# Inverse softmax denominators spread by transfers through memory, and the scaling moved to GpSimd

### What is the reference?

```
q_bits = einsum(q, proj) > 0 ; k_bits = einsum(k, proj) > 0     # 6 bits: 64 buckets
mask   = q_bucket[:, None] == k_bucket[None, :]
scores = where(mask, 0.125 * q @ k.T, -1e9)
attn   = exp(scores - max); attn = attn / (sum(attn) + 1e-9)
x      = attn @ v          # heads side by side: x is (2, 768, 512), read by the next layer
```

### Which lines change?

For all pairs but the last, the three transposes per half and VectorE's scaling go away. SyncE sends each half's 384 inverse denominators to a row in memory, waits for that, and loads the row back, repeated over the head's 64 partitions. These eight transfers per pair are placed among the operand copies and loads of the same queue. GpSimd drops its widening for these pairs and multiplies the summed output by the spread rows, with a step for each half, in its own sequence. VectorE's reciprocal waits for the send of the half before in the same place instead of the widening. The bank of the weights' ring is free again with the low part's subtraction in every step. The last pair keeps the old way. SyncE's first turn of the loop is unrolled.

```diff
--- before.py
+++ after.py
@@ -140,6 +140,8 @@
 
 
         inv_wide = raw[:, 1, 2 * BANK - S:2 * BANK].rearrange("p (c t n) -> p c t n", c=2, t=HT)
+        inv_rows = raw[:, 1, 2 * BANK - S:2 * BANK].rearrange("p (c n) -> p c n", c=2)
+        inv_dram = nc.dram_tensor("inv_scratch", (4, HALF), F32).ap()
         gx_flat = gx[:].rearrange("p b n -> p (b n)")
         out_of_bucket = gx_flat[:, 0:S]
         bucket_sum = gx_flat[:, S:S + 2 * P].rearrange("p (c n) -> p c n", c=2)
@@ -221,6 +223,8 @@
         den_done = sem("den_done")
         inv_done = sem("inv_done")
         widened = sem("widened")
+        inv_sent = [sem(f"inv_sent{c}") for c in range(2)]
+        inv_spread = [sem(f"inv_spread{c}") for c in range(2)]
         shifted = sem("shifted")
         x_summed = sem("x_summed")
         x_parts = sem("x_parts")
@@ -310,10 +314,6 @@
                  6: ("bucket", 0), 8: ("bucket", 1), 9: ("bucket", 2)}
 
 
-        INVERSE_AT = {0: (0, 0), 1: (0, 1), 2: (0, 2), 5: (1, 0), 6: (1, 1), 7: (1, 2)}
-        INVERSE_READ = (3, 8)
-
-
         BUCKET_COLS = [[(0, 0, BANK)], [(0, BANK, S), (1, 0, S - BANK)], [(1, S - BANK, S)]]
 
 
@@ -335,10 +335,8 @@
 
             return 1 + 6 * pair + 3 * c + t + 1
 
-        def released(p, kind, i, first=False):
-
-            if kind == "weights" and i in INVERSE_AT and not first:
-                return x_parts, parts_of_x(p - 1, *INVERSE_AT[i])
+        def released(p, kind, i):
+
             return {"weights": (pt_lo, NS * p + i + 1), "prep": (prep_lo, 4 * (p + 1) + i + 1),
                     "bits": (bits_done, 2 * (p + 1) + i + 1), "bucket": (bucket_done, 3 * p + i + 1)}[kind]
 
@@ -348,7 +346,7 @@
             while k >= 0 and not has(USES[k], first, last):
                 k -= len(RING)
             if k >= 0:
-                return released(p, *USES[k], first)
+                return released(p, *USES[k])
             if first:
                 return prep_lo, 4 + (4, 2, 3)[k % len(RING)]
             while not has(USES[k], False, end):
@@ -407,17 +405,39 @@
                         (qk[h][64:128, KLB, :], out_of_bucket[rows, :])):
                     move(dst, src).then_inc(masks_moved[h], 16)
 
+            def send_inverse(p, h, c):
+
+                sp.wait_ge(inv_done, 4 * p + 2 * h + c + 1)
+                wait(sp, inv_spread[c], 32 * p + 16 * h - 16)
+                sp.dma_start(inv_dram[2 * h + c].rearrange("(t p) -> p t", p=P),
+                             inv_denom[:, c, :], allow_slow_non_contiguous=True).then_inc(inv_sent[c], 16)
+
+            def spread_inverse(p, h, c):
+
+                if h == 0 and c == 1:
+                    wait(sp, x_parts, parts_of_x(p - 1, c, 2))
+                sp.wait_ge(inv_sent[c], 32 * p + 16 * h + 16)
+                if h == 0 and c == 0:
+                    wait(sp, x_parts, parts_of_x(p - 1, c, 2))
+                sp.dma_start(inv_rows[64 * h:64 * h + 64, c, :],
+                             inv_dram[2 * h + c].unsqueeze(0).to_broadcast([64, HALF])).then_inc(inv_spread[c], 16)
+
             def copy_operands(p):
 
 
                 sp.wait_ge(prep_lo, 4 * (p + 1))
                 sp.wait_ge(s_ready, NQ * (p - 1) + 6)
                 move_parts(0, parts_moved[0])
+                send_inverse(p - 1, 0, 0)
+                spread_inverse(p - 1, 0, 0)
                 sp.wait_ge(bucket_done, 3 * p)
                 move_masks(0)
+                send_inverse(p - 1, 0, 1)
                 sp.wait_ge(s_ready, NQ * p)
                 move_parts(1, parts_moved[1])
                 move_masks(1)
+                spread_inverse(p - 1, 0, 1)
+                send_inverse(p - 1, 1, 0)
 
             def step(p, last=False):
                 if not last:
@@ -428,6 +448,9 @@
                 load_b_weights(p)
                 wait(sp, v_done[1], p)
                 load_v(p, 1)
+                spread_inverse(p - 1, 1, 0)
+                send_inverse(p - 1, 1, 1)
+                spread_inverse(p - 1, 1, 1)
 
             for h in range(2):
                 sp.dma_start(qn[:, :, h * D:(h + 1) * D],
@@ -449,7 +472,8 @@
             for i, m in enumerate((mu_k, mu_r)):
                 sp.dma_start(mu[:, i, :], m.rearrange("(t p) -> p t", p=P),
                              allow_slow_non_contiguous=True).then_inc(mu_loaded, 16)
-            with sp.Fori(1, PAIRS - 1) as p:
+            step(1)
+            with sp.Fori(2, PAIRS - 1) as p:
                 step(p)
             step(PAIRS - 1, last=True)
             sp.wait_ge(w_split, PAIRS)
@@ -571,15 +595,24 @@
                 nc.gpsimd.tensor_tensor(denom[:, u % 2, :], row_sum[:, HT * (u % 2):HT * (u % 2 + 1)],
                                         eps[:].to_broadcast([P, HT]), ALU.add).then_inc(den_done, 1)
 
-            def widen(p, u):
+            def widen(u):
 
                 c, h = u % 2, u // 2
-                pool.wait_ge(inv_done, 4 * p + u + 1)
-                if h == 0:
-                    pool.wait_ge(t_ready, NS * p + INVERSE_READ[c])
+                pool.wait_ge(inv_done, 4 * (PAIRS - 1) + u + 1)
                 nc.gpsimd.tensor_tensor(inv_wide[:, c, :, D * h:D * h + D],
                                         inv_denom[:, c, :].unsqueeze(2).to_broadcast([P, HT, D]),
                                         ones[:].unsqueeze(2).to_broadcast([P, HT, D]), ALU.mult).then_inc(widened, 1)
+
+            def scale_x(p, c):
+
+                pool.wait_ge(x_summed, 2 * p + c + 1)
+                pool.wait_ge(inv_spread[c], 32 * (p + 1))
+                x, inv = o_main[:, c], inv_rows[:, c]
+                if c == 0:
+                    nxt = xT[:, 1, bass.ds(p, 1), :].rearrange("p o n -> p (o n)")
+                    nc.gpsimd.tensor_tensor(nxt[:, 0:1], x[:, HALF - 1:HALF], inv[:, HALF - 1:HALF], ALU.mult)
+                dst = xT[:, c, bass.ds(p, 1), :].rearrange("p o n -> p (o n)")
+                nc.gpsimd.tensor_tensor(dst[:, 1:1 + HALF], x, inv, ALU.mult).then_inc(x_parts, HT)
 
             def shift_low(p, c):
 
@@ -622,6 +655,7 @@
                 if not first:
                     add_parts(p - 1, 1)
                     denominator(p, 1)
+                    scale_x(p - 1, 1)
                 if last:
                     mix_block_0(2)
                 split_v(p, 1, n + 1, first)
@@ -629,7 +663,8 @@
                     split_b_weights(p, n + 2)
                     denominator(0, 0)
                     denominator(0, 1)
-                widen(p, 0)
+                if last:
+                    widen(0)
                 denominator(p, 2)
                 if last:
                     mix_block_0(3)
@@ -642,7 +677,8 @@
                     pool.wait_ge(w_split, p + 1)
                 if not last:
                     shift_low(p, 0)
-                widen(p, 1)
+                if last:
+                    widen(1)
                 denominator(p, 3)
                 if not last:
                     split_v(p + 1, 0, n + 3)
@@ -650,11 +686,14 @@
                 else:
                     pool.wait_ge(den_done, 4 * p + 4)
                 shift_low(p, 1)
-                widen(p, 2)
+                if last:
+                    widen(2)
                 add_parts(p, 0)
                 if not last:
                     denominator(p + 1, 0)
-                widen(p, 3)
+                    scale_x(p, 0)
+                else:
+                    widen(3)
 
             split_v(0, 0, const_steps[0] + 1, first=True)
             const_steps[0] += 1
@@ -779,22 +818,19 @@
                         last = mm(dst[:, c0:c1], qk[h][:, qs, rows], qk[h][:, ks, c0:c1], start, not start)
                 last.then_inc(s_ready, 1)
 
-            def inverse_rows(p, c, t, dst):
+            def inverse_rows(c, t, dst):
 
                 if t == 0:
-                    pe.wait_ge(widened, 4 * p + 3 + c)
+                    pe.wait_ge(widened, 3 + c)
                 return nc.tensor.transpose(dst, inv_wide[:, c, t, :], ident[:])
 
-            def weights_t(p, m, first=False):
+            def weights_t(p, m):
 
                 u, kt = m // 6, m % 6
                 if kt == 0:
                     pe.wait_ge(exp_done, NQ * p + HT * (u + 1))
                 dst = ring_bank("weights", m)
                 last = transposed(dst, [prob[:, (HT * u + t) % 6, kt * P:(kt + 1) * P] for t in range(HT)])
-                if m in INVERSE_AT and not first:
-                    c, t = INVERSE_AT[m]
-                    last = inverse_rows(p - 1, c, t, bank(dst)[:, HALF:HALF + P])
                 last.then_inc(t_ready, 1)
 
             def values(p, m):
@@ -845,7 +881,7 @@
                 for m in steps(first, end):
                     u, kt = m // 6, m % 6
                     wait(pe, *bank_free(p, ("weights", m), first, last, end))
-                    weights_t(p, m, first)
+                    weights_t(p, m)
                     use = EXTRA.get(m)
                     if use and has(use, first, last):
```

(28 more changed lines are left out.)

### What did one profiled run look like?

The page is one execution under the profiler, slowest core; times in us unless marked ns, Lnnn a source line. Parts: engine busy times, 40 slices in busy tenths (PEclk is TensorE's granted clock), DMA queues, the critical chain, the costliest instruction groups (busy, mean ns, idle before and its releaser), DMA issues.

```text
span 731.3 us, 12466 instructions
## 1 busy us (share of the span) xinstructions
PE 707.6 (97%) x3908; PEld 633.6 (87%) x3908; DVE 395.6 (54%) x741; ACT 328.6 (45%) x694; POOL 187.2 (26%) x231
## 2 busy tenths in 40 slices
PE   6899999999999989999999999999999999999998
PEld 5788888888898879888888888898998999899987
DVE  3899998989999886553654744222311131112112
ACT  3687978878787973333433544232111111111110
POOL 2533554626345683000000354152000000000000
PEclk9999999999999999999999999999999999999999
DMA  8765758576564400000010042220300020001001
GB/s 185 164 136 140 172 136 200 123 187 152 132 163 101 109 23 11 1 0 7 0 63 1 0 133 77 84 87 30 130 1 0 1 86 0 0 0 44 1 0 44
DMA packets 59663, 53.48 MB, mean 73 GB/s; under 512 B 33904, under 2 KB 48752, under 8 KB 58672
## 3 DMA queue, kind: packets, MB, share of 16 engines
q1 hardware_dynamic: 57920, 52.29, 28.4%
q10 hardware_dynamic: 1712, 0.79, 0.5%
HBM read 23.57 MB, written 3.15 MB: 37 GB/s over the span
## 4 chain that ended last, share of the span: by engine, by line
PE 84%; DVE 5%; DMA 4%; issue 2%; ACT 2%; POOL 1%; SPq 1%; DVEq 0%; ACTq 0%; POOLq 0%
PE psum L693 76%; PE psum L709 7%; DMA chunks<-chunks 4%; DVE row_min L1294 2%; DVE chunks L1250 1%; PE psum L921 1%; ACT chunks L1047 1%; DVE xT L1315 1%; DVE chunks L1258 1%; DMA proj_in<-in_proj_dram 1%; PE psum L786 1%; ACT o_main L1047 0%; POOL chunks L517 0%; SPq L363 0%; ACT chunks L1060 0%
## 5 line engine op out<-in xcount | busy, mean ns | idle before, releaser
L693 PE MATMUL psum<-chunks 128*128 128x512 f32 (+2 forms) x1200 | 254.8, 360 | 4.4 <-DMA chunks<-chunks 3.7
L693 PEld LDWEIGHTS psum<-chunks 128*128 128x128 f32 x1200 | 211.5, 189 | 28.5 <-issue 4.5
L1506 DVE SCALAR_TENSOR_TENSOR al<-psum,ah 128x384 fp32r<-128x384 f32 x64 | 35.7, 557 | 201.0 <-ACT ah L1228 201.0
L693 PE MATMUL psum<-uTh,chunks 128*128 128x384 f32 x512 | 141.6, 339 | 0.0
L1250 DVE TENSOR_TENSOR chunks<-psum,chunks 128x384 fp32r<-128x384 f32 x242 | 129.1, 547 | 14.5 <-ACT chunks L1047 12.7
L1228 ACT ACTIVATE ah<-psum 128x384 fp32r<-128x384 f32 x64 | 31.5, 492 | 221.3 <-PE psum L693 221.3
L693 PE MATMUL psum<-chunks,ah 128*128 128x512 f32 x384 | 121.9, 399 | 0.0
L517 POOL TENSOR_TENSOR chunks<-raw,chunks 128x512 f32 (+4 forms) x48 | 67.9, 1438 | 180.5 <-ACT chunks L1047 179.2
L693 PE MATMUL psum<-chunks,v_split 128*128 128x384 f32 x384 | 110.4, 369 | 2.5 <-ACT o_main L1047 0.9
L709 PE MATMUL psum<-ident,x 128*128 128x128 f32 x660 | 106.0, 274 | 5.8 <-DVE chunks L1250 4.7
L1047 ACT CAST chunks<-psum 128x384 fp32r<-128x384 f32 x192 | 91.7, 482 | 35.6 <-PE psum L709 20.3
(11 more groups left out here) (86 smaller groups left out, 575.3 us busy)
## 6 DMA issues: line engine op xcount, KB each, us to landing
chunks<-chunks SPq DMA_DIRECT2D x15, 576.0 KB, 4.7
raw<-in_moe_w_ch_dram SPq DMA_DIRECT2D x32, 256.0 KB, 2.8
chunks<-chunks SPq DMA_DIRECT2D x15, 384.0 KB, 6.1
vn<-in_v_dram SPq DMA_DIRECT2D x16, 192.0 KB, 3.6
out_dram<-res SPq DMA_DIRECT2D x12, 256.0 KB, 2.1
chunks<-chunks SPq DMA_DIRECT2D x15, 192.0 KB, 6.4
x<-in_q_dram SPq DMA_DIRECT2D x14, 192.0 KB, 2.9
chunks<-in_bucket SPq DMA_DIRECT2D x14, 192.0 KB, 3.8
```

The lines of the kernel that those rows point to most:

```text
L693: return nc.tensor.matmul(dst, a, b, start=start, stop=stop)
L1506: nc.vector.scalar_tensor_tensor(out=al[:, f % 2, :], in0=bank(f % 2, HALF), scalar=0.0, in1=ah[:, f % 2, :].bitcast(F32), op0=ALU.max, op ...
```

### How long did it take before?

| what | value |
|---|---|
| median of 3 runs | 735.17 us (734.6 to 736.12) |
| profiled execution | 733.44 us, span 731.3 us |
| busy over the span: TensorE, VectorE, ScalarE, GpSimd | 707.6, 395.6, 328.6, 187.2 us |
| from 115 to 160 us (45 us): TensorE, VectorE, ScalarE, GpSimd busy | 43.38, 40.28, 36.46, 19.72 us |
| the same stretch: share of the DMA engines busy | 0.73 |
| waits of TensorE from 115 to 205 us | for VectorE: 2.2 and 0.8 us; for others none listed |
| landing of the load of the mixing factors (4-byte elements), median | 4.8 us |

### Faster or slower?

Run time went up by 14.5%.

The changed kernel takes 841.19 us (median of 4 runs, 840.07 to 843.2) against 734.88 us before (733.26 to 736.12): a ratio of 1.1453, 95% interval 1.1429 to 1.1476. It is slower by 106 us. The profiled execution has a span of 841.3 us and a mean granted clock of 0.934.

A forecast was written before the change was run, and what follows sets the result against it. TensorE was taken to set the pace in the seven rounds after the first. Transposes -4.6, VectorE's scalings -0.5 and longer waiting for operand copies +1.0 gave about -4.1 us: 731.2 us, range 726.5 to 740.0.

The forecast's parts named there:

- the transfers were charged by their bytes: Four pairs of small transfers per round: about 0.4 MB added to some 6 MB, charged 1 us for ScalarE waiting longer.
- The rival: SyncE's queue: next head's masks behind two sends, 1.5 us late a round, 10.5 us in seven, near 741 us; slower 0.26.
- main sum: Seven rounds after the first: TensorE -4.6, VectorE -0.5, ScalarE's longer wait +1.0, about -4.1 us.
- the inverse denominators leave earlier than GpSimd needs them: SyncE's queue: the columns leave before GpSimd needs them; late scaled output, read only next stage, costs nothing.
- GpSimd's multiplications: GpSimd per pair: two wide multiplications of about 1 us each replace four widenings of 0.506 us, so even.
- VectorE's work: VectorE loses six scalings of 0.280 us per pair, 11.8 us in all, mostly beside TensorE; credited 0.5 us.

### Why was the prediction wrong?

**Outcome and main cause.** 731.2 us was forecast, in a range of 726.5 to 740.0, and 841.19 us came, 106 us above before. The cause is the send of the inverse denominators through memory, which the change put into SyncE's queue: 384 pieces of 4 bytes, written side by side into one row of 1.5 KB in memory. Each took 7.3 to 10.3 us to land where the chain shows it, four times per round. With nothing changed but the distance between the pieces (256 bytes) and the source of the spread, the landing was 3.0 us and the kernel took 736.1 us; with the pieces written to SBUF instead, 2.7 us and 731.3 us. Each of these two is a single run, but the gap is over 100 us. The source of the spread does not explain it: a kernel with the dense sends and that same source, in which SyncE does not even wait for them, took 795.7 us.

**How it cost the time.** First, SyncE issues in order, and it stood still for a landing before it could issue the spread and the copies behind it: 45.3 us in two rounds, and one round lasted 49.45 us against 31.66 us before. With SyncE waiting for no landing, and the spreads reading a row of weights, the kernel took 795.7 us, 45 us less; with every wait kept and the spreads moved to later places it took 802.9 us, 38 us less, though there TensorE waited 14.8 us of 160 for rows that now came late. Second, the dense send also holds other transfers when nothing waits for it. Without the wait, loads of v landed after 10.2 us, against 3.8 us beside the sends to SBUF, and moving the dense sends to ScalarE's queue left 791.1 us, so it is not only the order within a queue. This is the 60 us or so that stay without the wait. It is not a second share of the 106 us: in the changed kernel itself, where SyncE stands still beside most sends, a load of v landed in 4.2 us.

**The failed step: the transfers were charged by their bytes.** The forecast put 0.4 MB of small transfers beside 6 MB and charged 1 us for all the waiting. The sum held nothing for SyncE standing still at four landings a round, nor for what the sends hold back; in place of that 1 us the runs showed a loss of some 106 us. (The 6 MB are 5.4 MB by the trace of before, 172 GB/s over a round of 31.66 us, which changes nothing.) Bytes were no measure: the same 1.5 KB as 128 pieces of 12 bytes landed in 4.0 us and the kernel took 752.1 us. The Trainium skill, "DMA: Bandwidth & Descriptors", section "Specifications", gives 512 bytes as the least size for full rate and says that smaller transfers are done as read-modify-write; the long landing of 4-byte pieces in one row, and its fall at a pitch of 256 bytes, agree with such updates getting in each other's way, but no run shows that mechanism itself. The size alone does not tell the cases apart, since the pieces 256 bytes apart are as small and landed in 3.0 us.

**The rival was named, with a wrong price.** The forecast's way to the slower side was that the masks would stand behind two sends and come 1.5 us later a round, for 741 us (by its own figures 741.7, as its main sum of -4.1 gives 731.1 and not 731.2). The direction was right: TensorE waited for the masks up to 9.2 us at a time. The landing was taken as 4.8 us from the load of the mixing factors, which reads scattered elements of 4 bytes; the send writes them, and took 7.3 to 10.3 us. The path was too short as well: the first masks of a round stand behind the landing of only one send of that round, but two further sends must land before SyncE may load the next q and k and copy the next parts, and so they delay the whole next round.

**A step that failed beside it.** The forecast said that the inverse denominators leave earlier than GpSimd needs them. In the changed kernel GpSimd waited for the spread rows up to 13.3 us at a time.

**What held.** GpSimd's multiplications took 1,008 ns each, as estimated at about 1 us. VectorE's work did become less: from 100 to 260 us it was busy 140.4 us with the sends to SBUF and 146.5 us in the kernel before. Whether this gains time is not shown: with the sends to SBUF the kernel took 731.3 us, 2.2 us less than the median before and 0.9 us below the lowest of its seven runs, but with the pieces 256 bytes apart it took 736.1 us, 2.6 us more than before, each in one run. The forecast net gain was 4.1 us.

**What stays open.** Why neighbouring pieces in one row are slow was not tried, nor whether the hold of other transfers sits in the transfer engines or in the memory. Nor was a whole kernel with the inverse denominators themselves going through a row that is not dense.

### What carries over to other kernels?

Price a transfer by how it is cut and where the pieces land, not by its bytes: 1.5 KB written as 384 neighbouring elements of memory took 7.3 to 10.3 us, and 3.0 us when they lay 256 bytes apart. Take that price from a transfer of the same direction, since the scattered read of 4.8 us said little of the scattered write. And before a dependent pair of transfers is put into an in-order queue, list what stands behind each wait, and follow it through the whole round.

### What did the runs show of the hardware that was not expected?

A scattered write into one dense row can hold another queue's transfers while its own records show little: issued by ScalarE, the sends took 2.4% of the engines' time, and SyncE's load of v landed after 9.3 us, against 3.8 us beside the same pieces sent to SBUF. The hold shows in the other queue, whose transfers kept the engines busy 76.9% of the time for 21.76 MB, against 67.8% for 24.40 MB. The Trainium skill, "DMA: Bandwidth & Descriptors", section "Issuing engines are not separate DMA queues", says that transfers of all issuing engines run on the same 16 DMA engines; the 791.1 us with the sends on ScalarE's queue, against 795.7 us without the wait on SyncE's, agrees.

After TensorE's idle time the granted clock was 0.50 in the stretch from 139 to 150 us, and it was 1.00 from 151 to 152 us. Three transposes took 0.84 us at the lower level and 0.49 us at the higher, as TensorE's timeline of the kernel after shows (start us, length us):

```profile
146.26 0.84 PE L748 MATMUL psum<-ident,x 128*128 128x128 f32 x3
...
151.11 0.49 PE L748 MATMUL psum<-ident,x 128*128 128x128 f32 x3
```

So the late transfer cost TensorE its own lateness here, and then part of the speed of the work that followed.
